# Moving the stores of the weighted heads and normalisers of each quad from SyncE's DMA queue to ScalarE's, with the stacked keys and queries loaded under a semaphore of their own

### What is the reference?

```python
# attention, per step t (all in float32)
m_new = maximum(f_gate[t] + m, i_gate[t])
f_stab, i_stab = exp(f_gate[t] + m - m_new), exp(i_gate[t] - m_new)
C = f_stab * C + i_stab * outer(v[t], k[t])       # 40 x 40 per head
n = f_stab * n + i_stab * k[t]
y[t] = sigmoid(o_gate[t]) * (C @ q[t]) / maximum(abs(n @ q[t]), 1.0)
# block 1 (d_ff 1024) and block 2 (d_ff 768), on x = y as 3072 x 320
x = ((x @ w1) * (x @ w2) @ w3) @ w_out
x = maximum(maximum(x @ v1, x @ v2), x @ v3) @ v_out
```

### What was edited?

The diff has four parts. The loads of the stacked keys and queries (`qk_s`) of chunks 1 to 5 get semaphores of their own (`rows_in`) and a function of their own (`load_stack`), which waits for the split of the keys two quads before (`k_ok`), where `load_quad` waited for `weighted` of the quad before; it is called one quad ahead of `load_quad`. The stores (`ship`) are issued by ScalarE after the weight exponentials of a tile. `last_product`, an order of the last output products in which the low parts come later, is used in block 2 of every chunk. The gating of the next chunk's input is spread over hidden tiles 3, 4 and 5 of block 2, where each step did all three parts at one tile; `bring_gates` moves from quad 4 to quad 7.

```diff
--- before.py
+++ after.py
@@ -141,7 +141,7 @@
         stage = sb("stage", [P, NSTAGE, STAGE_W])
 
         s = {}
-        for name in ("gates_in", "quad_in0", "quad_in1", "kg_in0", "kg_in1", "val_in0", "val_in1", "warm_ok", "w3_second", "mask_r",
+        for name in ("gates_in", "quad_in0", "quad_in1", "rows_in0", "rows_in1", "kg_in0", "kg_in1", "val_in0", "val_in1", "warm_ok", "w3_second", "mask_r",
                      "c_in",
                      "sel_ok", "zero_ok", "k_hi", "k_ok", "q_hi", "q_ok", "c_hi", "c_lo", "stage_in0",
                      "stage_in1", "stage_in2", "phi_out", "phi_rest", "half_ok", "lasts_ok", "now_ok", "o_out", "ident_ok", "causal_ok",
@@ -154,6 +154,7 @@
                      "x1_ok", "rem_tmp", "rem_sum", "o_ok", "end_rem", "end_first", "end_second"):
             s[name] = sem(name)
         quad_in = [s["quad_in0"], s["quad_in1"]]
+        rows_in = [s["rows_in0"], s["rows_in1"]]
         val_in = [s["val_in0"], s["val_in1"]]
         kg_in = [s["kg_in0"], s["kg_in1"]]
         e_in = [s["e_in0"], s["e_in1"]]
@@ -330,12 +331,6 @@
 
             return isinstance(c, int) and c == CHUNKS - 1
 
-        def quad_loaded(c, k):
-
-            if isinstance(c, int) and c == 0:
-                return 16 * (k // 2 + 1)
-            return 16 * (2 * (c * (QUADS // 2) + k // 2 + 1) - QUADS // 2)
-
         def once_loaded(c, k):
 
             return 16 * (c * (QUADS // 2) + k // 2 + 1)
@@ -438,11 +433,19 @@
                 load_rows(0, k, DIM)
                 load_keys(0, k)
 
+            def load_stack(c, k):
+
+                n, slot = quad(c, k), k % 2
+                if isinstance(c, int) and c == 1 and k < 2:
+                    sp.wait_ge(s["scored"], n - 1)
+                else:
+                    sp.wait_ge(s["k_ok"], split(n) - 1)
+                sp.dma_start(qk_s[:, slot].rearrange("r a n -> r (a n)"), qkT[c, k]).then_inc(rows_in[slot], 16)
+
             def load_quad(c, k):
                 n = quad(c, k)
                 wait(sp, s["weighted"], n - 1)
                 load_decay(c, k)
-                load_rows(c, k, ST)
                 if not final(c):
                     load_keys(c, k)
 
@@ -467,16 +470,6 @@
                 else:
                     sp.wait_ge(s["evacuated"], quad(c, k) - 1)
                 sp.dma_start(e_s[:, slot, :], e_d[c, k].partition_broadcast(EN)).then_inc(e_in[slot], 16)
-
-            def ship(c, k):
-
-                b, half, slot = k // QPB, k % QPB, k % 2
-                r0 = slot * 2 * 32
-                sp.wait_ge(s["evacuated"], quad(c, k) + 1)
-                sp.dma_start(n_d[c, half * HQ:(half + 1) * HQ, b, :].unsqueeze(0),
-                             y_t[r0 + DIM:r0 + EN, :].rearrange("o (h t) -> o h t", t=L)).then_inc(y_out[slot], 16)
-                sp.dma_start(y_d[c, half * HQ * DIM:(half + 1) * HQ * DIM, b * L:(b + 1) * L].rearrange("(h d) t -> d h t", d=DIM),
-                             y_t[r0:r0 + DIM, :].rearrange("d (h t) -> d h t", t=L)).then_inc(y_out[slot], 16)
 
             def bring_n(c):
                 for slot in range(2):
@@ -570,6 +563,7 @@
                     bring_y(c)
                     bring_r(c)
                 for k in range(2):
+                    load_stack(c + 1, k)
                     load_quad(c + 1, k)
                     load_values(c + 1, k)
                     if first:
@@ -577,16 +571,20 @@
                             load_piece(n)
                 if first:
                     stack_state(c)
+                    load_stack(c + 1, 2)
                 for k in range(2):
                     load_fading(c + 1, k)
                 if last_stored:
                     store_group(c - 1)
+                if not first:
+                    load_stack(c + 1, 2)
                 for k in range(2, QUADS):
                     load_quad(c + 1, k)
                     if k >= 3:
-                        ship(c + 1, k - 3)
                         load_fading(c + 1, k - 1)
-                    if k == 4:
+                    if k + 1 < QUADS:
+                        load_stack(c + 1, k + 1)
+                    if k == QUADS - 1:
                         bring_gates(c + 1)
                     load_values(c + 1, k)
                     if first:
@@ -595,10 +593,7 @@
                 if first:
                     for n in loads_behind[:2]:
                         load_piece(n)
-                ship(c + 1, QUADS - 3)
                 load_fading(c + 1, QUADS - 1)
-                ship(c + 1, QUADS - 2)
-                ship(c + 1, QUADS - 1)
                 if first:
                     for n in loads_behind[2:]:
                         load_piece(n)
@@ -662,7 +657,7 @@
                 if isinstance(c, int) and c == 0:
                     pool.wait_ge(decay_in[k], 16)
                 else:
-                    pool.wait_ge(quad_in[slot], quad_loaded(c, k))
+                    pool.wait_ge(quad_in[slot], once_loaded(c, k))
                 d4 = decay(c, k).rearrange("p (h t) -> p h t", t=L)
                 pool.tensor_tensor(d4, d4, causal[:].unsqueeze(1).broadcast_to([P, HQ, L]), ALU.add).then_inc(s["masked"], 1)
 
@@ -781,7 +776,7 @@
             def first_scores(k):
 
                 slot = k % 2
-                pe.wait_ge(quad_in[slot], quad_loaded(0, k))
+                pe.wait_ge(quad_in[slot], once_loaded(0, k))
                 wait(pe, s["weighted"], k)
                 for h in range(HQ):
                     hs = slice(h * L, (h + 1) * L)
@@ -879,7 +874,7 @@
             def block2_out(c, j):
                 q = hidden(c, AB_TILES + j)
                 pe.wait_ge(s["gm_hi"], q + 1)
-                if final(c) and j == M_TILES - 1:
+                if j == M_TILES - 1:
                     last_product(acc, wo[:, j, :], gm[:, j % 2, 0, :], gm[:, j % 2, 1, :], q + 1,
                                  s["acc_full"]).then_inc(s["gm_used"], 1)
                     return
@@ -1097,15 +1092,25 @@
             def k_hi(c, k):
 
                 n, slot = quad(c, k), k % 2
-                act.wait_ge(quad_in[slot], quad_loaded(c, k))
+                act.wait_ge(rows_in[slot], 16 * ((c - 1) * (QUADS // 2) + k // 2 + 1))
                 wait(act, s["scored"], n)
                 act.activation(k_st[:], k_s[:, slot, :], ACT.Identity, scale=k_low[0:ST, :]).then_inc(s["k_hi"], 1)
 
             def q_hi(c, k):
                 n, slot = quad(c, k), k % 2
-                act.wait_ge(quad_in[slot], quad_loaded(c, k))
+                act.wait_ge(rows_in[slot], 16 * ((c - 1) * (QUADS // 2) + k // 2 + 1))
                 wait(act, s["attended"], n - 1)
                 act.activation(q_st[:, slot, :], q_s[:, slot, :], ACT.Identity, scale=q_low[0:ST, :]).then_inc(s["q_hi"], 1)
+
+            def ship(c, k):
+
+                b, half, slot = k // QPB, k % QPB, k % 2
+                r0 = slot * 2 * 32
+                act.wait_ge(s["evacuated"], quad(c, k) + 1)
+                act.dma_start(n_d[c, half * HQ:(half + 1) * HQ, b, :].unsqueeze(0),
+                             y_t[r0 + DIM:r0 + EN, :].rearrange("o (h t) -> o h t", t=L)).then_inc(y_out[slot], 16)
+                act.dma_start(y_d[c, half * HQ * DIM:(half + 1) * HQ * DIM, b * L:(b + 1) * L].rearrange("(h d) t -> d h t", d=DIM),
+                             y_t[r0:r0 + DIM, :].rearrange("d (h t) -> d h t", t=L)).then_inc(y_out[slot], 16)
 
             def c_hi(c):
 
@@ -1225,6 +1230,8 @@
                     left_copy(c, i)
                     if more:
                         quad_acts(c + 1, i)
+                        if i >= 2:
+                            ship(c + 1, i - 2)
                     hidden_hi(c, i)
                     if isinstance(c, int) and c == 0:
                         for n in hi_beside1[i]:
@@ -1241,8 +1248,17 @@
                 copy(x1T[:, 1, 0, :], acc[1][:]).then_inc(s["x1_hi"], 1)
                 act.wait_ge(s["rem_sum"], c + 1)
                 copy(x1T[:, 2, 0, :], rem_s).then_inc(s["x1_hi"], 1)
+                if more:
+                    ship(c + 1, QUADS - 2)
                 for j in range(M_TILES):
                     left_copy(c, AB_TILES + j)
+                    if more and j == 0:
+                        ship(c + 1, QUADS - 1)
+                    if more and j == 4:
+                        x_hi(c + 1, 0)
+                        x_hi(c + 1, 1)
+                    if more and j == 5:
+                        x_hi(c + 1, 2)
                     if isinstance(c, int) and c == 0:
                         for n in hi_beside2[j]:
                             piece_hi(n)
@@ -1252,9 +1268,6 @@
                     if more and j == 1:
                         for u in range(3):
                             x_gate(c + 1, u)
-                    if more and j == 4:
-                        for u in range(3):
-                            x_hi(c + 1, u)
                 act.wait_ge(s["acc_full"], 4 * c + 3)
                 wait(act, s["o_out"], 16 * 3 * c)
```

(10 more changed lines are left out.)

### What did one profiled run look like?

The page is one execution under the profiler, slowest core; times in us unless marked ns, Lnnn a source line. Parts: engine busy times, 40 slices in busy tenths (PEclk is TensorE's granted clock), DMA queues, the critical chain, the costliest instruction groups (busy, mean ns, idle before and its releaser), DMA issues.

```text
span 687.5 us, 10863 instructions
## 1 busy us (share of the span) xinstructions
PE 663.4 (96%) x3427; PEld 545.0 (79%) x3427; DVE 424.7 (62%) x696; ACT 287.7 (42%) x581; POOL 123.8 (18%) x163
## 2 busy tenths in 40 slices
PE   8999798999999999999999999999999999999997
PEld 6888686787788887788888788878788788788785
DVE  7689666865677755677854676864666744422423
ACT  2767545452554432544432554531554521322211
POOL 4533213324043102032201122201021100000000
PEclk9999899999999999999999999999999999999999
DMA  7888586356276135276226166316156211100001
GB/s 234 278 237 234 141 214 173 101 152 167 92 182 165 40 99 153 54 191 159 69 71 175 45 163 179 84 49 191 46 156 171 79 43 57 38 1 0 1 1 38
DMA packets 54453, 81.21 MB, mean 118 GB/s; under 512 B 6138, under 2 KB 29882, under 8 KB 54418
## 3 DMA queue, kind: packets, MB, share of 16 engines
q1 hardware_dynamic: 53906, 80.06, 42.3%
q10 hardware_dynamic: 512, 0.70, 0.3%
HBM read 69.96 MB, written 7.55 MB: 113 GB/s over the span
## 4 chain that ended last, share of the span: by engine, by line
PE 78%; DMA 8%; DVE 7%; issue 2%; ACT 2%; SPq 1%; DVEq 0%; ACTq 0%
PE ring L712 49%; PE acc L712 19%; DMA qk_s<-in_qkT 5%; PE ybank L712 5%; PE sbank L712 3%; DMA stage<-in_wmax 3%; PE tbank L712 2%; ACT gm L1048 1%; DVE gm L1406 1%; DVE sc_s L1304 1%; DMA w1o_raw<-in_wout 1%; DVE hid L1425 1%; DVE q_st L1314 1%; DVE x1T L1529 0%; DVE x_raw L1370 0%
## 5 line engine op out<-in xcount | busy, mean ns | idle before, releaser
L712 PE MATMUL ring<-x1T,mx_hi 128*128 128x512 f32 x432 | 152.3, 393 | 3.7 <-ACT left L1048 3.6
L712 PE MATMUL ring<-xT,ab_hi 128*128 128x512 f32 x384 | 139.4, 404 | 0.0
L1048 ACT ACTIVATE gm<-hid 128x512 fp32r<-128x512 f32 x84 | 53.1, 632 | 174.1 <-DVE hid L1425 123.0
L667 POOL TENSOR_TENSOR decay_s<-decay_s,causal 128x512 f32<-128x512 f32 x41 | 56.4, 1377 | 299.2 <-DMA qk_s<-in_qkT 287.4
L712 PEld LDWEIGHTS ring<-x1T,mx_hi 128*128 128x128 f32 x432 | 81.1, 188 | 23.8 <-ACT left L1048 5.7
L712 PE MATMUL acc<-gm,wp 128*128 128x512 f32 x384 | 98.3, 398 | 1.2 <-DVE gm L1406 1.2
L1406 DVE TENSOR_TENSOR gm<-hid,gm 128x512 fp32r<-128x512 f32 x84 | 60.0, 715 | 63.2 <-ACT gm L1048 63.2
L712 PEld LDWEIGHTS acc<-gm,wp 128*128 128x128 f32 x384 | 70.9, 188 | 17.4 <-issue 1.5
L712 PE MATMUL ring<-x1T,mx_lo 128*128 128x512 f32 x216 | 84.2, 390 | 0.0
L712 PEld LDWEIGHTS ring<-xT,ab_hi 128*128 128x128 f32 x384 | 72.8, 190 | 14.3 <-ACT xT L1048 0.2
L1048 ACT ACTIVATE left<-ring 128x512 f32<-128x512 f32 x84 | 49.6, 590 | 72.0 <-PE ring L712 71.9
(11 more groups left out here) (175 smaller groups left out, 960.9 us busy)
## 6 DMA issues: line engine op xcount, KB each, us to landing
qk_s<-in_qkT SPq DMA_DIRECT2D x40, 480.0 KB
decay_s<-phi_d SPq DMA_DIRECT2D x41, 256.0 KB, 3.8
vn_s<-in_vn SPq DMA_DIRECT2D x48, 84.0 KB, 6.2
w_raw<-in_w3T SPq DMA_DIRECT2D x7, 512.0 KB, 5.3
e_s<-e_d SPq DMA_DIRECT2D x40, 82.0 KB
y_d<-y_t SPq DMA_DIRECT2D x40, 80.0 KB
out_y<-stage SPq DMA_DIRECT2D x11, 256.0 KB, 2.2
xT<-r_d SPq DMA_DIRECT2D x35, 80.0 KB
```

The source lines that it names most:

```text
L667: pool.tensor_tensor(d4, d4, causal[:].unsqueeze(1).broadcast_to([P, HQ, L]), ALU.add).then_inc(s["masked"], 1)
L712: return pe.matmul(o, l, r, start=start, stop=stop)
L1048: return act.activation(o, i, ACT.Copy)
```

### How long did it take before?

| | |
|---|---|
| median of 3 runs | 691.91 us (690.15 to 693.06) |
| profiled execution, its own time | 689.19 us |
| span of the profile | 687.5 us |
| PE busy | 663.4 us (96%) |
| VectorE (DVE) busy | 424.7 us (62%) |
| ScalarE (ACT) busy | 287.7 us (42%) |
| mean DMA share, 60 to 68 us and 68 to 76 us | 0.82, 0.68 |
| PE busy in the stretch 70 to 140 us | 61.21 us of 70 |
| PE busy in the stretch 250 to 363 us | 110.98 us of 113 |
| granted PE clock, 68 to 76, 80 to 84, 84 to 94, 94 to 105 us | 1.00, 0.54, 0.84, 1.00 |

### Faster or slower?

Change in run time: -1.4%.

The kernel after takes 681.28 us (median of 4 runs, 680.27 to 685.63), beside 692.12 us of the kernel before in the same comparison (4 runs, 690.15 to 693.06). The ratio is 0.9859, with a 95% interval of 0.9812 to 0.9907. The profiled executions stand closer together: 681.32 us after (span 679.6) and 689.19 us before (span 687.5), so the traces have 7.9 us of difference to explain.

What follows compares the result with a forecast made beforehand. The prediction took TensorE to bound the kernel, its matmuls busy for 663.4 of 687.5 us. Its terms, 4 + 2 + 5 - 1 = 10 us gained, gave 682 us, with a range of 676 to 689 us.

Steps and rivals of the forecast that it cites:

- the second of its three terms: End of each chunk: spreading the gating, splits and ring-bank copy over three tiles should remove about 5 us in all.
- the first: Start of the first chunk: an earlier load of stacked keys and queries wins 4 us, the clock some 2 us.
- an edit that it had dismissed: Late low parts in the last output product, claimed to add almost nothing.
- The first chunk, 4 us from an earlier load of keys and queries and 2 us from the clock: Third stack goes out about 2.4 us earlier: 4 of 7.0 us of TensorE's wait gone, some 2 us from the clock.
- The end of each chunk, 5 us from spreading the gating: TensorE's 3.6 us behind ScalarE's delayed copy and most of 3.7 us behind low parts go, about 5 us in all.
- The last product: Late low parts in the last product add almost nothing, since tile 5 shows no wait of its own.
- The stores on ScalarE's queue: Two more issues of up to 0.73 us per quad on ScalarE cost perhaps 1 us, mostly in the first chunk.

### Why was the prediction right, and which of its terms were wrong?

The main cause of the gain is the end of each chunk, in two parts that work on different waits: VectorE's and ScalarE's gating of the next input is spread over three tiles of block 2, and the last output product does most of its high parts before its low parts. With these two alone the kernel took 682.51 us, beside 690.38 us of the kernel before in the same comparison; with the whole change it took 681.28 us beside 692.12. In chunks 1 to 4 of the traces, 416.34 us became 410.57 us with the two, and 410.37 us with everything. So 5.8 of 6.0 us are theirs.

- **The total.** The forecast was 682 us, with a range of 676 to 689, and 681.28 us was measured. The mechanism of the second of its three terms was right; the mechanism of the first was wrong, and an edit that it had dismissed gave about as much as the gating. That the sum fits owes something to luck.
- **The first chunk, 4 us from an earlier load of keys and queries and 2 us from the clock.** This is the step that failed. The load did go out 2.35 us earlier, and ScalarE began on it 4.9 us earlier, but TensorE's stall of 4.6 us at 77 us became one of 4.7 us at 84 us, now behind the decays of the same quad. The forecast left out that the stall needs the decays too, and that the early loads go ahead of them: GpSimd masked them 13.4 us after their issue, where it was 9.2 us in the kernel with the loads put back late and all else kept, which took 680.96 us. The other two traces with early loads have 10.0 and 12.7 us, so all three lie above it and the size is not settled. The granted clock over 80 to 105 us is 0.86 before and after, so the 2 us from it were absent. Over all of chunk 0 the change saved 2.1 us; the two edits at its end, without any change to the loads, saved 2.7 us.
- **What the DMA changes did there instead.** They moved time from one block to the other. Block 1 of chunk 0 took 70.9 to 71.8 us in the four traces with the old loads and 67.0 to 69.4 us in the four with the new ones, the one with the loads put back late being the shortest. What those four share are the semaphores of their own, by which GpSimd masks a quad's decays without waiting for its keys and queries, and the gates' load at quad 7; which of the two counts was not tried. Block 2 of chunk 0 gave the time back, 47.0 us in the kernel after and 44.2 us with the two edits alone.
- **The end of each chunk, 5 us from spreading the gating.** The mechanism was right and its size was not shown. Alone it made chunks 1 to 4 shorter by 2.4 us and the kernel took 686.41 us beside 691.0 us (a gain of 1 to 6 us by its interval); taken out of the whole change it gave the same 2.4 us back, and the kernel took 682.0 us. The forecast had counted most of the 3.7 us wait for the low parts with it; with the gating alone that wait stayed at 3.7 us. The copy's wait that it does remove falls from 3.6 to 0.5 us.
- **The last product, which was to "add almost nothing, since tile 5 shows no wait of its own".** This was a misreading. Of the 3.7 us, 2.5 us are five waits of 0.4 to 0.6 us before the second half of a chunk's last 16 matmuls, which is tile 5 of block 2, one in each of chunks 0 to 4. With the restart behind it, such a wait costs 4.53 - 3.81 = 0.7 us in chunk 1. With this edit alone the kernel took 686.77 us beside 690.38 us, chunks 1 to 4 became 2.4 us shorter, and the 3.7 us fell to 0.8. The row's count (8 times, at most 0.6 us) was the clue: short waits that come in every round.
- **The stores on ScalarE's queue, a cost of perhaps 1 us, mostly in the first chunk.** The traces bear this out. In chunks 1 to 4 the kernels with and without it are 0.1 us apart. In the first chunk ScalarE stood 2.58 us until the last store could be issued, a weight piece was split 3.3 us later, and TensorE waited 1.1 us behind what followed from it; such waits stand in all three traces with the stores on ScalarE and in none of the five others. Over the whole kernel, with the stores back on SyncE it took 679.6 us against 681.28; the intervals overlap (ratios to before 0.9801 to 0.9866 and 0.9812 to 0.9907), so the timings alone do not show the cost. The Trainium skill ("Trainium Kernel Development and Optimization", Key Constraints) states that DMAs of the SP, ACT and POOL queues run on the same 16 engines and that using several "only saves the sequencer's issue time". The traces of chunks 1 to 4 agree: the issuing moved (the queue with the smaller load went from 0.70 to 4.07 MB), the stretch of four chunks did not change.

What stays open is the size of each effect in the first chunk. Its stretch is 113.2 to 117.8 us in the eight traces, with one trace for each kernel, and the single runs of the kernel after lie between 680.27 and 685.63 us. The timings don't tell the kernel after (681.28 us) from the one without its DMA changes (682.51 us). Waits of 0.3 to 0.5 us for the low parts at the end of block 1, one or two in chunks 1 to 4, stand in all four traces with the old loads and in none with the new ones, also where the stores or the loads were put back. They hardly count: with the two edits alone two of them are left, and the four chunks took 0.2 us more than with the whole change.

### What carries over to other kernels?

Before crediting a wait to a cause, look at the instruction it stands before: two waits of similar length at the end of a loop body had two causes, and an edit for one left the other untouched to the tenth. When one of several loads that a step needs is moved forward, ask which load lands last then, and which it holds up; here the stall only changed its name. When a store moves to an engine's own queue, ask what stands behind it in that queue while its data is not ready yet. Where the start of a kernel scatters by more than the effect sought, compare a stretch between two fixed instructions in its steady part, which repeated to 0.1 us here.

### What did the runs show of the hardware?

In the kernel before, TensorE waited 1.1 us for ScalarE's copy of the ring bank at tile 4 of block 2 in chunks 1 and 2, and not at all in chunk 3, although the program is the same. What differs is GpSimd's work beside it. In chunks 1 and 2 VectorE's three multiplications with two inputs in SBUF took 3.25 us while GpSimd masked decays and weighed keys; single ones of them took 0.68 to 1.79 us. In chunk 3, where GpSimd has no keys to weigh for the last chunk and was done in time, they took 1.89 us. The timeline of chunk 3 in the kernel before:

```profile
480.28 1.30 POOL L667 TENSOR_TENSOR decay_s<-decay_s,causal 128x512 f32<-128x512 f32 x1 [1.82 <-DMA qk_s<-in_qkT]
...
482.25 1.89 DVE L1370 TENSOR_TENSOR x_raw<-x_raw,xT 128x512 f32<-128x512 f32 x3
```

GpSimd slowed as well: its product of a quad's keys took 0.47 us with VectorE elsewhere and 0.90 us beside these multiplications. The Trainium skill ("SBUF — State Buffer", section "SBUF: two separate sides") says that a VectorE instruction with two SBUF inputs and a GpSimd one that reads SBUF take turns at a shared port pair, the other blocking for the whole instruction. The traces agree in that both grow together; no run here took the overlap away on purpose. It would explain why spreading the gating paid where it did. From the first matmul of block 2 to that of the next chunk, chunks 1 and 2 went from 46.4 to 45.0 and 45.3 us with the gating spread alone, and chunks 3 and 4 only from 45.4 and 45.2 to 45.1 us.
